# Value products by pairs of key tiles, cluster products in the denominators' bank, and a fifth sum on GpSimd, in attention with two MLPs behind it

## What was changed

TensorE: value products of two key tiles follow each other, in slots 0, 2 and 4 of a head instead of one tile in each slot; odd slots send two maxima first. The products with the cluster centres write bank 7, which the denominators use, no longer bank 4, which the maxima use; so do the mean squares and their widening, which come later. In odd heads GpSimd adds the sixth tile too, and the denominators take one product less. The maxima no longer take the last row of q1 and k1. The start-up and the DMAs that place rows come in another order, and the weights' next loads are issued before the last head's output is placed. The work on x before the MLPs moves by one or two heads.

```diff
-    N_P1, N_P2 = 11 * DMA, 2 * DMA
+    KM, KR = D + NCL, D + NCL + 1
+    N_P1, N_P2 = 9 * DMA, 4 * DMA
-        ps_cluster = psum[:, 4, 0:2 * TG]
+        ps_cluster = psum[:, 7, 0:2 * TG]
+        def n_add(h):
+            return 5 if h % 2 else 4
+        def added_by(h):
+            return 9 * (h // 2) + 4 * (h % 2)
...
             def place_first(G):
...
-                sp.wait_ge(lowered, 2 * G + 2)
-                sp.dma_start(k1[p][KR - 1:KR].bitcast(F32), lo[D:D + 1].bitcast(F32)).then_inc(placed1[p], DMA)
-                sp.wait_ge(rounded, N_RND * G + 6)
-                sp.dma_start(q1[p][KR - 1:KR].bitcast(F32), q1[p][0:1].bitcast(F32)).then_inc(placed1[p], DMA)
                 if G == 0:
                     sp.wait_ge(cl_dve, 4 * G + 4)
                     place_rows(G, q1[p], 0)
             def place_second(G):
+                sp.wait_ge(lowered, 2 * G + 2)
+                sp.dma_start(k1[p][KR - 1:KR].bitcast(F32), lo[D:D + 1].bitcast(F32)).then_inc(placed2[p], DMA)
...
+            def place_last(G):
+                p = G % 2
+                sp.wait_ge(rounded, N_RND * G + 6)
+                sp.dma_start(q1[p][KR - 1:KR].bitcast(F32), q1[p][0:1].bitcast(F32)).then_inc(placed2[p], DMA)
+            def ahead(g, base, w, f, cols):
+                for par in range(2):
+                    load_wi(g, base + f + par + 2, par, w, f + par + 2, cols)
+                    load_wo(g, base + f + par + 1, 1 - par, w, f + par + 1, cols)
...
+                if h == BH:
+                    ahead(0, 0, w1, 0, IN1)
                 if live(h - 1):
                     place_x(h - 1)
+                if h % 2 == 0 and 0 <= G < NPAIR:
+                    place_last(G)
...
# GpSimd
-                if h in (13, 14):
-                    rest_of_x(0, 2 * (h - 13))
+                if h == 15:
+                    rest_of_x(0, 0)
+                    rest_of_x(0, 1)
                 if live(h):
                     add(h, 4)
-                if h in (13, 14):
-                    rest_of_x(0, 2 * (h - 13) + 1)
+                if h == 15:
+                    rest_of_x(0, 2)
+                if live(h) and n_add(h) == 5:
+                    add(h, 5)
+                if h == 15:
+                    rest_of_x(0, 3)
# ScalarE
-                    if h == 12 and kt == 0:
+                    if h == 13 and kt == 0:
                         root(0)
-                    if h == 12 and kt == 5:
+                    if h == 13 and kt == 5:
                         copy_rr()
-                    if h in (13, 14) and kt in (2, 4):
-                        round_x(0, 2 * (h - 13) + kt // 2 - 1)
+                    if h == 14 and kt == 5:
+                        round_x(0, 0)
+                    if h == 15 and kt < 3:
+                        round_x(0, kt + 1)
# TensorE
             def maxima(h, w):
...
-                    C = (h + 2) // 2
-                    pe.wait_ge(cl_dve, 4 * min(C, NPAIR - 1) + 1)
-                    if h == 13:
-                        pe.wait_ge(ms_set, 1)
-                    if h == 14:
-                        pe.wait_ge(rr_copied, 1)
...
-                t.matmul(ps_max[w % NM], q1[p][0:KR, i, P * j:P * j + P],
-                         k1[p][0:KR, i, HALF * f:HALF * f + HALF], start=True, stop=True).then_inc(max_scored, 1)
+                t.matmul(ps_max[w % NM], q1[p][0:KM, i, P * j:P * j + P],
+                         k1[p][0:KM, i, HALF * f:HALF * f + HALF], start=True, stop=True).then_inc(max_scored, 1)
             def denominators(h):
                 wait(pe, rden_set, 4 * h - 3)
-                pe.wait_ge(added, NADD * (h + 1))
-                for src, first in ((acc[h % 2], True), (p_of(h, KT - 1), False)):
+                pe.wait_ge(cl_dve, 4 * min((h + 4) // 2, NPAIR - 1) + 1)
+                if h == 11:
+                    pe.wait_ge(ms_set, 1)
+                if h == 13:
+                    pe.wait_ge(rr_copied, 1)
+                pe.wait_ge(added, added_by(h + 1))
+                parts = [acc[h % 2]] if n_add(h) == 5 else [acc[h % 2], p_of(h, KT - 1)]
+                for n, src in enumerate(parts):
...
             def slot(h, kt):
-                if live(h + 1) and kt < 4:
+                top = live(h + 1) and kt < 4
+                if h == 12 and kt == 1:
+                    pe.wait_ge(rden_set, 4 * 10 + 1)
+                    sum_squares(0, 7)
+                if top:
                     maxima(h + 1, 3 * kt)
+                if top and kt % 2:
+                    maxima(h + 1, 3 * kt + 1)
                 if live(h):
                     scores(h, kt, 0)
-                if live(h + 1) and kt < 4:
+                if top and kt % 2 == 0:
                     maxima(h + 1, 3 * kt + 1)
+                if top and kt % 2:
+                    maxima(h + 1, 3 * kt + 2)
                 if live(h):
                     scores(h, kt, 1)
-                if live(h + 1) and kt < 4:
+                if top and kt % 2 == 0:
                     maxima(h + 1, 3 * kt + 2)
                 if kt == 4 and live(h + 1):
                     turn_m(h + 1)
-                if kt < 2 and live(h - 1):
-                    pv(h - 1, kt + 4)
-                if kt >= 2 and live(h):
+                if kt == 0 and live(h - 1):
+                    pv(h - 1, 4)
+                    pv(h - 1, 5)
+                if kt in (2, 4) and live(h):
                     pv(h, kt - 2)
+                    pv(h, kt - 1)
...
-                    if h == 11:
-                        pe.wait_ge(m_copied, 13)
-                        sum_squares(0, 4)
-                    if h == 12:
-                        pe.wait_ge(m_copied, 14)
-                        widen_rr(0, 4)
+                    if h == 13:
+                        pe.wait_ge(rden_set, 4 * 12 + 1)
+                        widen_rr(0, 7)
```

More of the change, by code:

```diff
@@ L42, in attention_and_mlps @@
     DT = DM // P
-    NS, NM, NP_, NADD = 3, 2, 8, 4
-    KR = D + NCL + 1
-    N_P1, N_P2 = 11 * DMA, 2 * DMA
+    NS, NM, NP_ = 3, 2, 8
+    KM, KR = D + NCL, D + NCL + 1
+    N_P1, N_P2 = 9 * DMA, 4 * DMA
     N_RND = 6
@@ L154, in live @@
             return 0 <= h < BH
+        def n_add(h):
+            return 5 if h % 2 else 4
+        def added_by(h):
+            return 9 * (h // 2) + 4 * (h % 2)
         def p_of(h, kt):
             return p_all[(KT * h + kt) % NP_]
-        N_CONST, N_CONST_DVE = 5, 4
+        N_CONST, N_CONST_DVE = 7, 3
         block = ctx.enter_context(nc.Block())
@@ L178, in _ @@
                 sp.dma_start(dst, src).then_inc(par_in, DMA)
-            sp.wait_ge(const_dve, N_CONST_DVE)
             def place_rows(G, t, c):
@@ L243, in _ @@
                     sp.wait_ge(lowered, 2 * (N - 2) + 2)
+                    sp.wait_ge(rounded, N_RND * (N - 2) + 6)
                     load_raw(N)
@@ L255, in group @@
             def group(g):
[L256 to L261, removed]
+                if g > 0:
+                    ahead(g, 0, w1, 0, IN1)
                 with sp.Fori(1, F1 // 2 - 1) as j:
-                    ahead(0, w1, 2 * j, IN1)
+                    ahead(g, 0, w1, 2 * j, IN1)
                 load_wi(g, F1, 0, w2, 0, IN2)
@@ L268, in group @@
                 with sp.Fori(0, F2 // 2 - 1) as j:
-                    ahead(F1, w2, 2 * j, IN2)
+                    ahead(g, F1, w2, 2 * j, IN2)
                 if more(g):
@@ L293, in _ @@
             g.memset(big_col[:], BIG).then_inc(const, 1)
+            for i in range(2):
+                g.memset(k2[i][0:1].bitcast(F32), -1.0).then_inc(const, 1)
             pool.wait_ge(const, N_CONST)
@@ L320, in rest @@
                 if i == 0 and G > 0:
-                    pool.wait_ge(placed1[(G - 1) % 2], ((G - 1) // 2 + 1) * N_P1)
                     pool.wait_ge(placed2[(G - 1) % 2], ((G - 1) // 2 + 1) * N_P2)
@@ L332, in add @@
                 else:
-                    pool.wait_ge(added, NADD * h + i - 1)
+                    pool.wait_ge(added, added_by(h) + i - 1)
                     first = acc[h % 2]
@@ L362, in _ @@
                     rest(G, 1)
+                if live(h):
+                    add(h, 3)
                 if h % 2 == 1 and pairs:
                     below_first(G)
-                if live(h):
-                    add(h, 3)
                 if h in (10, 11):
@@ L400, in _ @@
             s.activation(cen_n[:, 1:2], cen_n[:, 0:1], ACT.Sqrt).then_inc(cen_act, 1)
-            act.wait_ge(const_dve, N_CONST_DVE)
+            act.wait_ge(const_dve, 1)
             act.wait_ge(cen_pe, 1)
@@ L418, in exp @@
                         oh, ok = divmod(o, KT)
-                        if ok <= NADD:
-                            act.wait_ge(added, NADD * oh + max(ok, 1))
+                        if ok <= n_add(oh):
+                            act.wait_ge(added, added_by(oh) + max(ok, 1))
                         else:
@@ L468, in copy_rr @@
                 act.wait_ge(rr_wide, 1)
```

(72 more changed lines are left out.)

## The computation

```python
q, k, v: (2, 8, 768, 64) f32; centroids: (8, 16, 64)
q_assign = argmax(q_n . c_n); k_assign = argmax(k_n . c_n)       # normalised rows
scores = where(q_assign == k_assign, q . k / sqrt(64), -1e9)
attn = softmax(scores);  x = (attn @ v) as (1536, 512)
xn = x / rms(x) * rms_g                                          # 512 -> 1536 -> 512
x = (silu(xn @ w_gate) * (xn @ w_val)) @ w_out
r = max(x @ w_in, 0);  out = (s * r * r + b) @ w_out2            # 512 -> 2048 -> 512
```

## The kernel as it stood

| | before |
|---|---|
| median of 3 runs | 865.27 us (865.01 to 866.89) |
| profiled execution, its own time | 872.18 us |
| its span | 870.4 us |
| PE busy | 819.0 us (94%) |
| DVE / ACT / POOL busy | 520.1 / 341.6 / 208.0 us |
| chain that ended last | PE 83%, issue 5%, DVE 4%, POOL 3%, ACT 2% |
| first maxima on PE | at 25.01 us |
| first matmul of the MLPs | at 296.06 us |

### Profiler output for the unedited kernel

One profiled execution on the slowest core, in us unless ns is written; L12 is line 12 of the kernel. 1 busy time (PEld: TensorE's weight loads), 2 busy tenths in 40 slices (PEclk: granted clock), 3 DMA queues, 4 the chain that ended last, 5 costly groups with the idle time before them and its releaser, 6 DMA issues.

```text
span 870.4 us, 11774 instructions
## 1 busy us (share of the span) xinstructions
PE 819.0 (94%) x3809; PEld 609.8 (70%) x3809; DVE 520.1 (60%) x870; ACT 341.6 (39%) x583; POOL 208.0 (24%) x157
## 2 busy tenths in 40 slices
PE   1799999999798999999999999999999999999997
PEld 0455555555554578887877888887888888878886
DVE  3546666666447475457686654547776644557664
ACT  4346656656544423224332432324333322233332
POOL 4167567767455540000150000000110000000000
PEclk9999999999699999999999999999999999999999
DMA  4332334232123052322223433222233433123221
GB/s 135 86 92 66 90 100 125 68 110 73 36 64 96 12 164 100 108 72 73 98 72 108 140 127 107 74 73 96 74 102 114 161 106 108 62 72 99 95 96 60
DMA packets 38006, 80.82 MB, mean 93 GB/s; under 512 B 6232, under 2 KB 10328, under 8 KB 37968
## 3 DMA queue, kind: packets, MB, share of 16 engines
q1 hardware_dynamic: 37776, 80.26, 29.6%
q10 hardware_dynamic: 192, 0.10, 0.1%
HBM read 62.98 MB, written 3.15 MB: 76 GB/s over the span
## 4 chain that ended last, share of the span: by engine, by line
PE 83%; issue 5%; DVE 4%; POOL 3%; ACT 2%; DMA 1%; SPq 0%; ACTq 0%; DVEq 0%; POOLq 0%
PE psum L946 7%; PE psum L952 7%; PE psum L947 7%; PE psum L830 7%; PE psum L820 5%; PE psum L964 5%; PE psum L979 5%; PE psum L980 5%; PE psum L984 5%; PE psum L970 5%; PE psum L965 5%; PE psum L925 4%; PE psum L799 4%; PE psum L926 4%; PE psum L930 4%
## 5 line engine op out<-in xcount | busy, mean ns | idle before, releaser
L609 DVE TENSOR_REDUCE m_half<-psum 128x1 f32<-128x384 f32 x192 | 104.2, 555 | 70.2 <-PE psum L820 69.1
L423 ACT ACTIVATE p_all<-psum 128x384 f32<-128x384 f32 x192 | 88.9, 488 | 95.5 <-PE psum L802 92.9
L946 PE MATMUL psum<-x_hi,q 128*128 128x512 f32 x288 | 112.5, 391 | 1.6 <-DVE k L666 1.6
L947 PE MATMUL psum<-x_hi,k 128*128 128x512 f32 x288 | 112.1, 389 | 0.0
L820 PE MATMUL psum<-k,q 81*128 81x384 f32 x192 | 79.6, 423 | 26.8 <-DMA q<-rows_t 14.4
L722 DVE TENSOR_TENSOR acc<-p_all,psum 128x512 f32<-128x512 f32 x36 | 24.7, 686 | 122.5 <-ACT p_all L532 122.5
L485 ACT ACTIVATE q<-raw 128x512 fp32r<-128x512 f32 x84 | 53.1, 632 | 112.5 <-PE psum L984 73.2
L335 POOL TENSOR_TENSOR acc<-acc,p_all 128x768 f32<-128x768 f32 x48 | 89.1, 1856 | 13.7 <-ACT p_all L423 11.9
L820 PEld LDWEIGHTS psum<-k,q 81*128 81x128 f32 x192 | 39.8, 208 | 70.7 <-DVE m_half L609 28.7
L345 POOL TENSOR_TENSOR x_lo<-xn,x_hi 128x512 fp32r<-128x512 f32 x12 | 17.2, 1447 | 299.9 <-ACT x_hi L474 299.9
L830 PE MATMUL psum<-p_all,vv 128*64 128x384 f32 x384 | 86.8, 534 | 0.0
(11 more groups left out here) (124 smaller groups left out, 1532.5 us busy)
## 6 DMA issues: line engine op xcount, KB each, us to landing
raw<-w_dram SPq DMA_DIRECT2D x132, 256.0 KB, 3.0
raw<-w_dram SPq DMA_DIRECT2D x36, 512.0 KB, 3.6
raw<-qk_dram SPq DMA_DIRECT2D x8, 768.0 KB, 5.6
vv<-v_dram SPq DMA_DIRECT2D x8, 384.0 KB, 3.4
k<-k SPq DMA_DIRECT2D x8, 384.0 KB, 3.5
q<-lo SPq DMA_DIRECT2D x8, 384.0 KB
x_t<-x_h SPq DMA_DIRECT2D x32, 96.0 KB, 2.2
out_dram<-p_all SPq DMA_DIRECT2D x12, 256.0 KB, 2.4
```

Source lines behind the costliest of these rows:

```text
L423: s.activation(p_of(h, kt)[:, HALF * e:HALF * e + HALF], psum[:, n % NS, 0:HALF], ACT.Exp, scale=SCALE).then_inc(exped, 1)
L609: d.tensor_reduce(m_half[:, w // 2, w % 2:w % 2 + 1], ps_max[w % NM], AX.X, ALU.max).then_inc(max_taken, 1)
L946: t.matmul(bank, wi_hi[par][:, q], x_hi[:, c, :], start=(c == 0), stop=False)
L947: t.matmul(bank, wi_lo[par][:, q], x_hi[:, c, :], start=False, stop=False)
```

## Measured

The kernel now needs 3.1% less time.

The changed kernel takes 840.3 us (median; 836.96 to 840.58) against 866.08 us before (865.01 to 868.89): ratio 0.9689, 95% interval 0.9654 to 0.9723, or 25.8 us less. The profiled execution took 840.13 us with a span of 838.3 us. That of the kernel before was 6.1 us above its median (872.18 us), so the two traces differ by 32.1 us, 6 us more than the runs do.

A forecast was written before the change was run, and what follows sets the result against it. The prediction took TensorE to bound the attention stage, with 83% of the chain of waits. Terms removing 40 us, less about 13 and 3 given back, made net 24 us: 841 us, range 829 to 854.

The forecast's parts named there:

- the bursts: Attention: two maxima first in odd slots and slots without a value block hold TensorE about 0.8 us a head, 13 us.
- the bank: Attention: cluster products in the other bank take out TensorE's wait on cl_t, 5.5 us removed.
- the squares: Around the sum of squares TensorE idles 4.8 us, then runs at a low clock; summing later removes 10.8 us.
- the join: Start of the MLPs: GpSimd's fifth addition with four x remainders in the last head delays them by 3 us.
- Blocks of value products: Attention: six blocks a head become three, net 42 fewer at 0.32 us for entering and leaving, 13.4 us removed.
- The start: Start of the kernel: earlier row placements shorten TensorE's 14.4 us wait by about 5 us.
- The fifth sum: Odd heads' denominators: GpSimd's fifth sum spares TensorE eight groups of four products, 5.2 us removed.

## Looking back

### Why the prediction came out right, and which of its terms did not

The forecast was 841 us (829 to 854), the result 840.3. But several of its terms, 40 us removed less 16 given back, were wrong and cancelled. That the total came within 1 us is in part luck: the net charge for the bursts and the bank was by the estimate below some 6 us too large, the squares 4 us too large and the join 2 us too small. What the runs show in their place:

- **Blocks of value products: mechanism and size right, and the largest single part.** The forecast took 0.32 us for entering and leaving a block of column-tiled f32 products and 42 blocks fewer, 13.4 us. With single tiles put back alone the MLPs began 14.8 us later, 0.35 us a block, and the kernel took 854.09 us, 11.5 us more by the ratios to the kernel before. The Trainium skill, TensorEngine Tiling (Array Packing), Key Properties, says that changing the tiling mode drains TensorE; the traces agree, with the 0.35 us, and with f32 products without column tiles that follow a score after 0.18 us, as another score would.
- **The squares: cause right, size too large.** In the trace before, TensorE idled 4.3 us for GpSimd's sum of squares and then worked at the low clock, matmuls of 384 columns every 0.32 instead of 0.18 us. The forecast took 10.8 us from that. The kernel before with only this work moved one head later gained 6.7 us (3.8 to 9.6), though its trace gained 11.0: the profiled execution on which the term was built was itself 6.1 us slower than the median. With the early sum put back into the changed kernel, a wait of 2.58 us came back and the granted clock fell to 0.52 for 6.8 us; the MLPs began 5.4 us later, but the runs took only about 2 us more by the ratios. The Trainium skill, TensorE: Matmul & The Clock Gate, What's actually happening, has two clocks, 1.2 and 2.4 GHz, of which the lower is the default and activity releases the higher. The traces agree as to two levels, 0.32 and 0.18 us for the same product.
- **The start: size right, cause argued.** The forecast took about 5 us from placing rows earlier; 5.95 us came: the first maxima start at 19.06 instead of 25.01 us, and TensorE's wait for their rows is 9.0 instead of 14.4 us. No run put the old order back alone.
- **The fifth sum: right by the trace.** With GpSimd's sixth tile taken back in all odd heads, attention took 4.9 us more (forecast 5.2). By the timed ratios the whole kernel took 2.5 us more, within the noise; 1.8 us less waiting at the start of the MLPs is set against it.
- **The clusters' bank: wrong, 1.1 us instead of 5.5.** The step that failed is that the wait on cl_t, the clusters that VectorE transposes, would be gone with the bank and leave none in its place. VectorE transposes the clusters before it takes the next maxima in both kernels; where the bank no longer holds the first maximum back, the third waits for VectorE instead. With the bank alone put back, the wait on cl_t returned with 5.4 us, the wait on m_half, VectorE's maxima, fell by 3.0, and mid-attention took only 1.1 us longer.
- **Bursts without a value block: the waits came as forecast, the net charge did not.** The forecast charged 0.8 us a head, 13 us, for waits on VectorE and ScalarE. Such waits are there: in each odd slot the third maximum starts 0.45 us behind the score before it instead of 0.18, and the next score 0.28 behind that maximum instead of 0.18, about 0.75 us a head. The step that failed is that they were added in full: the kernel before already waited, in every second head, 0.71 us for VectorE's maxima and 0.9 on cl_t. Two heads took 30.83 us before and 28.61 after. Five blocks fewer at 0.35 us and a group of four products less at 0.65 make 2.40 us less; 2.22 were measured. So by this estimate all waits of two heads, the bank's gain included, grew by 0.2 us, where the forecast's terms make 0.7 (1.6 less 0.9). With the odd slots' maxima spread again, the MLPs began only 1.4 us earlier, 0.09 us a head: VectorE, at 0.55 us a maximum, holds TensorE in either order.
- **The join: cause right, size too small, 5 instead of 3 us.** The join is the place where the MLPs begin. GpSimd makes the four remainders of x in the last head among its additions of 1.8 us each; TensorE waits twice 2.5 us for them. With four additions instead of five, the wait was 3.2 us. The granted clock is 0.87 over the first 26 us of the MLPs, which held 1.00 before.

The lines on which the reading of the bursts rests: the maxima of a head turned to a row, two heads apart, before and after, then the wait of the kernel before.

```profile
97.30 0.52 PE L846 MATMUL psum<-ident_r,m_row 128*1 128x128 f32 x6
128.13 0.52 PE L846 MATMUL psum<-ident_r,m_row 128*1 128x128 f32 x6
```

```profile
86.39 0.52 PE L878 MATMUL psum<-ident_r,m_row 128*1 128x128 f32 x6
115.00 0.52 PE L878 MATMUL psum<-ident_r,m_row 128*1 128x128 f32 x6
```

```profile
101.22 0.34 PE L802 MATMUL psum<-q,k 128*128 128x384 f32 x1
102.27 0.45 PE L820 MATMUL psum<-k,q 81*128 81x384 f32 x1 [0.71 <-DVE m_half L609]
```

The main cause of the 25.8 us is thus less work around the same products on TensorE: 11.5 us (timed) to 14.8 us (trace) come from fewer tiling changes, about 6 each from the start and from the squares, 5 from the sums, 1 from the bank, and 5 are lost at the join. These sum to about 25 to 28 us, from runs and traces mixed, so the fit to 25.8 is no proof of each part. The traces' gain of 37.1 us up to the MLPs, less 5.0 lost in them, less the 6.1 us by which the profiled execution before was slow, gives 26.0.

### What to carry to other kernels

Price a change of tiling by start-to-start intervals, not by busy time: grouping the same products saved 0.35 us a block here although the engine counted as busy throughout. Before a wait is booked as gain, ask what its releaser does next: moving a buffer helps little where the same engine's fixed order makes the next wait, 1.1 us of 5.5 here. Waits of 0.3 us between matmuls show only between their starts, and in both kernels: charge the difference and not the new ones alone. A term read from a single profiled execution should be compared with the timed median first; here they differed by 6 us, more than most terms.

### What the runs showed of the hardware

A TensorE wait of 2.58 us, followed by products of one column, was enough for a stretch at the low clock (0.52 granted over 6.81 us). The changed kernel, whose largest wait in mid-attention was 0.5 us, kept 1.00 over the same 20 us. At its join, two waits of 2.5 us with one product between them were followed by 0.58 over 5 us.

A block of column-tiled f32 products between fp32r products of 384 columns, which follow each other every 0.18 us, cost 0.35 us for entering and leaving (14.8 us over 42 blocks).
